# The last two expert tiles behind the loops, with the last turns between the products of the tile in front

### What is the reference?

```python
for e in range(E):
    mask = e_idx == e
    if not mask.any():
        continue
    h = np.maximum(xc[mask] @ w1[e], 0.0)
    y[mask] = gate_w[mask, None] * (h @ w2[e])
out[do_compute] = xc + y
```

### Which lines change?

Two tiles (`loop_end` and `last_tile = loop_end + 1`) now stand behind the loops in place of one; the loops run one iteration less. For these two TensorE works in another order: the first product of the last tile, the `he_hi` part of the second product of the tile in front, the turns of the last tile's `he`, the `he_lo` part of the tile in front, and then the second product of the last tile, which goes to a bank of its own (`y_last_ps`, the bank of `turn_ps`). `he_hi_free` tells ScalarE when it may overwrite `he_hi`. No gather is made in these two steps. In all iterations GpSimd no longer waits for a scatter's landing right behind it, but after it has issued the next gather (`stored`).

```diff
-        y_ps = psum[:, 2560:3072]
+        y_ps, y_last_ps = psum[:, 2560:3072], turn_ps
...
# GpSimd
                 ).then_inc(y_out, 16)
+
+            def stored(k):
                 wait_apart(pool, y_out, 16 * k + 16)
                 pool.sem_inc(y_free, 1)
...
                 wait_apart(pool, xe_turned, j + EARLY)
                 wait_apart(pool, kept, j)
                 fetch(j)
+
+                stored(j - 1)
                 keep(j)
...
-            with pool.Fori(0, last_tile) as j:
+            with pool.Fori(0, loop_end) as j:
                 fetch_next(j + 3)
                 store(j)
+            stored(loop_end + EARLY - 1)
+            store(loop_end)
+            stored(loop_end + EARLY)
             store(last_tile)
-            wait_apart(pool, rec_in, 16 * last_tile + 16 * 4)
+            stored(last_tile + EARLY)
+            wait_apart(pool, rec_in, 16 * loop_end + 16 * 4)
...
# ScalarE
-            with act.Fori(0, last_tile) as j:
+            with act.Fori(0, loop_end) as j:
                 out_ht(j + EARLY)
                 high_halves(j + 1)
                 out_he(j + EARLY + 1)
                 out_xe(j + EARLY + 2)
+            out_ht(loop_end + EARLY)
+            high_halves(last_tile)
+            out_he(last_tile + EARLY)
+            act.wait_ge(he_hi_free, 1)
             out_ht(last_tile + EARLY)
...
# VectorE
-            with dve.Fori(0, last_tile) as j:
+            with dve.Fori(0, loop_end) as j:
                 low_ht(j + EARLY)
                 low_halves(j + 1)
                 low_xe(j + EARLY + 2)
                 finish(j)
+            low_ht(loop_end + EARLY)
+            low_halves(last_tile)
+            finish(loop_end)
+
             low_ht(last_tile + EARLY)
-            finish(last_tile)
+            finish(last_tile, y_last_ps)
...
# TensorE
-            with pe.Fori(0, last_tile) as j:
+            with pe.Fori(0, loop_end) as j:
                 turn_he(j + EARLY)
                 first_product(j + EARLY + 1, place(j + 1))
                 turn_gathered(j + 2)
                 second_product(j + EARLY, place(j))
+            turn_he(loop_end + EARLY)
+            p_last = place(last_tile)
+            first_product(last_tile + EARLY, p_last)
+            pe.wait_ge(y_ready, loop_end + EARLY + 1)
+            p = place(loop_end)
+            second_high(loop_end + EARLY, p, y_ps).then_inc(he_hi_free, 1)
+
+            pe.wait_ge(ht_low, 2 * (loop_end + EARLY) + 2)
             turn_he(last_tile + EARLY)
-            second_product(last_tile + EARLY, place(last_tile))
+            second_low(loop_end + EARLY, p, y_ps)
+            second_high(last_tile + EARLY, p_last, y_last_ps)
+            second_low(last_tile + EARLY, p_last, y_last_ps)
```

More of the change, by code:

```diff
@@ L248, in routed_transformer_block @@
     tab_base, tab_p = sb("tab_base", [1, NTAB], I32), sb("tab_p", [1, NTAB], I32)
-    last_of = sb("last_of", [1, 1], I32)
+    loop_tiles = sb("loop_tiles", [1, 1], I32)
     tab_halves = sb("tab_halves", [1, NTAB], I32)
@@ L348, in routed_transformer_block @@
         he_done, he_out = sem("he_done"), sem("he_out")
+        he_hi_free = sem("he_hi_free")
         ht_turned, ht_out, ht_low = sem("ht_turned"), sem("ht_out"), sem("ht_low")
@@ L685, in _ @@
             pool.wait_ge(tab_ready, 1)
-            last_tile = number(pool, last_of[0:1, 0:1], MAXT + NE - 2)
-            with pool.Fori(0, last_tile) as j:
+            loop_end = number(pool, loop_tiles[0:1, 0:1], MAXT + NE - 3)
+            last_tile = loop_end + 1
+            with pool.Fori(0, loop_end) as j:
                 fetch_next(j + 3)
                 store(j)
+            stored(loop_end + EARLY - 1)
+            store(loop_end)
+            stored(loop_end + EARLY)
             store(last_tile)
-            wait_apart(pool, rec_in, 16 * last_tile + 16 * 4)
+            stored(last_tile + EARLY)
+            wait_apart(pool, rec_in, 16 * loop_end + 16 * 4)
         @block.scalar
@@ L875, in _ @@
             act.wait_ge(tab_ready, 1)
-            last_tile = number(act, last_of[0:1, 0:1], MAXT + NE - 2)
+            loop_end = number(act, loop_tiles[0:1, 0:1], MAXT + NE - 3)
+            last_tile = loop_end + 1
             high_halves(0)
@@ L1169, in tables @@
                 then(dve.tensor_copy(tab_p[:], c_e[:]))
-                then(dve.tensor_scalar(last_of[:], c_end[:, NE - 1:NE], 2.0, -1.0, ALU.max, ALU.add))
+                then(dve.tensor_scalar(loop_tiles[:], c_end[:, NE - 1:NE], 3.0, -2.0, ALU.max, ALU.add))
                 then(dve.tensor_scalar(c_h[:], c_e[:], 2.0, 2.0, ALU.mult, ALU.add))
@@ L1204, in low_halves, with mix, finish @@
                     low_half(h)
-            def mix(k, gate, x):
+            def mix(k, gate, x, src=y_ps):
                 dve.wait_ge(y_done, k + 2)
                 dve.wait_ge(y_free, k + 1)
-                dve.scalar_tensor_tensor(y_rows[:], y_ps, gate, x, ALU.mult, ALU.add).then_inc(y_ready, 1)
+                dve.scalar_tensor_tensor(y_rows[:], src, gate, x, ALU.mult, ALU.add).then_inc(y_ready, 1)
             def finish_early(i):
                 mix(i, rec_early[:, i, 1:2].bitcast(F32), xg_early[i][:])
-            def finish(j):
+            def finish(j, src=y_ps):
                 dve.wait_ge(kept, j + 1)
@@ L1217, in finish @@
                 x = x_keep[:, bass.ds(j % RING, 1), :].rearrange("p o d -> p (o d)")
-                mix(j + EARLY, gate, x)
+                mix(j + EARLY, gate, x, src)
             dve.sem_inc(y_ready, 1)
@@ L1247, in _ @@
             low_ht(2)
-            last_tile = number(dve, last_of[0:1, 0:1], MAXT + NE - 2)
+            loop_end = number(dve, loop_tiles[0:1, 0:1], MAXT + NE - 3)
+            last_tile = loop_end + 1
             low_halves(0)
@@ L1598, in turn_he, with second_high @@
                     last.then_inc(ht_turned, 1)
-            def second_product(k, p):
+            def second_high(k, p, dst):
                 h = 2 * p + 1
                 pe.wait_ge(w_split, h + 1)
-                pe.wait_ge(y_ready, k + 1)
                 for t in range(F2T):
@@ L1607, in second_product, with second_low @@
                     for part in range(2):
-                        pe.matmul(y_ps, he_hi[:, t, :], weights(h, part, DM * t), start=(t == part == 0), stop=False,
-                                  skip_group_check=True)
+                        mm = pe.matmul(dst, he_hi[:, t, :], weights(h, part, DM * t), start=(t == part == 0), stop=False,
+                                       skip_group_check=True)
+                return mm
+            def second_low(k, p, dst):
+                h = 2 * p + 1
                 for t in range(F2T):
@@ L1612, in second_product @@
                         pe.wait_ge(ht_low, 2 * k + t // 4 + 1)
-                    mm = pe.matmul(y_ps, he_lo[:, t, :], weights(h, 0, DM * t), start=False, stop=(t == F2T - 1),
+                    mm = pe.matmul(dst, he_lo[:, t, :], weights(h, 0, DM * t), start=False, stop=(t == F2T - 1),
                                    skip_group_check=True)
                 mm.then_inc(y_done, 1)
+            def second_product(k, p):
+                pe.wait_ge(y_ready, k + 1)
+                second_high(k, p, y_ps)
+                second_low(k, p, y_ps)
             pe.sem_inc(y_done, 1)
@@ L1635, in _ @@
             pe.wait_ge(tab_ready, 1)
-            last_tile = number(pe, last_of[0:1, 0:1], MAXT + NE - 2)
+            loop_end = number(pe, loop_tiles[0:1, 0:1], MAXT + NE - 3)
+            last_tile = loop_end + 1
             first_product(EARLY, place(0))
```

### What does the profiler show before the change?

One profiled execution on the slowest core, in us unless ns is written; L12 is line 12 of the kernel. 1 busy time (PEld: TensorE's weight loads), 2 busy tenths in 40 slices (PEclk: granted clock), 3 DMA queues, 4 the chain that ended last, 5 costly groups with the idle time before them and its releaser, 6 DMA issues.

```text
span 784.4 us, 14952 instructions
## 1 busy us (share of the span) xinstructions
PE 771.7 (98%) x4616; PEld 610.0 (78%) x4617; DVE 499.2 (64%) x1238; ACT 295.8 (38%) x738; POOL 250.6 (32%) x305
## 2 busy tenths in 40 slices
PE   7999999999999999999999999999999999999996
PEld 5666666656888888888888888889998888888885
DVE  6888878886343466756667576664658465665653
ACT  5777767774101121013111211112226165554642
POOL 5777776777850000002000200002221334323332
PEclk9999999999999999999999999999999999999999
DMA  9254344521347140001000010000171475665564
GB/s 186 75 119 113 82 110 111 119 58 41 108 54 3 19 156 1 0 1 54 0 0 0 0 54 1 1 0 1 55 222 59 136 238 200 217 198 199 176 219 144
DMA packets 88154, 69.27 MB, mean 88 GB/s; under 512 B 66962, under 2 KB 66962, under 8 KB 88104
## 3 DMA queue, kind: packets, MB, share of 16 engines
q1 hardware_dynamic: 83192, 62.93, 30.1%
q0 software_dynamic: 3696, 5.38, 2.3%
q10 hardware_dynamic: 1216, 0.30, 0.2%
HBM read 62.97 MB, written 8.84 MB: 92 GB/s over the span
## 4 chain that ended last, share of the span: by engine, by line
PE 85%; DMA 7%; issue 3%; DVE 2%; POOL 2%; POOLq 1%; ACT 0%; DVEq 0%
PE psum L1387 49%; PE psum L1357 6%; PE psum L1303 6%; PE psum L1333 6%; DMA xg<-out_dram,rec_next 4%; PE psum L1583 4%; DMA out_dram<-y_rows,rec_now 3%; PE psum L1608 3%; PE psum L1285 2%; PE psum L1588 2%; PE psum L1613 2%; PE psum L1434 1%; PE psum L1597 1%; DVE neg_max L913 1%; PE psum L1497 1%
## 5 line engine op out<-in xcount | busy, mean ns | idle before, releaser
L811 ACT ACTIVATE g<-psum 128x512 f32<-128x512 f32 (+1 forms) x80 | 44.4, 555 | 305.9 <-PE psum L1387 300.9
L1113 DVE TENSOR_TENSOR g<-psum,g 128x512 f32<-128x512 f32 (+1 forms) x80 | 51.0, 638 | 156.2 <-ACT g L811 154.5
L596 POOL DMA_INDIRECT lists<-rec,slot_i x18 | 19.2, 1069 | 330.5 <-DVE slot_i L1051 326.6
L571 POOL TENSOR_SCALAR probs<-probs,row_inv 128x384 f32<-128x384 f32 (+2 forms) x96 | 98.9, 1040 | 51.0 <-DVE row_inv L920 51.0
L1387 PE MATMUL psum<-x_hi,wi_hi 128*128 128x512 f32 x256 | 100.1, 391 | 0.0
L1387 PE MATMUL psum<-x_hi,wi_lo 128*128 128x512 f32 x256 | 99.7, 389 | 0.0
L1387 PE MATMUL psum<-x_lo,wi_hi 128*128 128x512 f32 (+1 forms) x256 | 99.6, 389 | 0.0
L714 ACT ACTIVATE probs<-psum,neg_max 128x576 f32<-128x576 f32 (+2 forms) x144 | 74.5, 526 | 31.4 <-DVE neg_max L913 30.0
L1143 DVE TENSOR_TENSOR we<-w_half,we x96 | 59.4, 692 | 33.8 <-ACT we L696 33.8
L913 DVE TENSOR_REDUCE neg_max<-psum 128x1 f32<-128x576 f32 (+2 forms) x144 | 63.0, 485 | 14.2 <-PE psum L1333 14.2
L696 ACT ACTIVATE we<-w_half (+1 forms) x112 | 60.1, 620 | 31.4 <-PE psum L1588 25.3
(11 more groups left out here) (239 smaller groups left out, 1499.0 us busy)
## 6 DMA issues: line engine op xcount, KB each, us to landing
w_half<-in_moe_w_dram SPq DMA_DIRECT2D x64, 512.0 KB
out_dram<-x_rows SPq DMA_DIRECT2D x18, 256.0 KB
q_rows<-in_q_dram SPq DMA_DIRECT2D x30, 144.0 KB, 3.0
k_rows<-in_k_dram SPq DMA_DIRECT2D x30, 144.0 KB, 3.4
v_rows<-in_v_dram SPq DMA_DIRECT2D x32, 128.0 KB, 2.3
w_raw<-in_moe_w_in_dram SPq DMA_DIRECT2D x16, 256.0 KB, 3.6
w_raw<-in_moe_w_out_dram SPq DMA_DIRECT2D x16, 256.0 KB, 2.6
wide_x<-w_rows SPq DMA_DIRECT2D x4, 256.0 KB, 4.6
```

Of the source, the lines that this page charges most:

```text
L571: pool.tensor_scalar(p, p, row_inv[:, j, m:m + 1], None, ALU.mult).then_inc(short_normed, 1)
L1113: dve.tensor_tensor(g_f, h_at(f, first, last), g_f, ALU.subtract).then_inc(g_done, 1)
```

### How fast was the old version?

| what | before |
|---|---|
| median of 3 runs (lowest to highest) | 786.96 us (786.84 to 787.45) |
| profiled execution, its own time | 786.07 us |
| its span | 784.4 us |
| TensorE busy | 771.7 us, 98% of the span |
| VectorE busy | 499.2 us, 64% |
| ScalarE busy | 295.8 us, 38% |
| GpSimd busy | 250.6 us, 32% |
| TensorE granted clock | 0.999 |

### What was expected?

The prediction took TensorE to bound the loops, so only the end could move: the last mix starts at 777.7 instead of 779.60, what follows is unchanged, 1.9 us (0.24%) less in sum, giving 785.0 us, between 784.2 and 786.2.

### What happened to the run time?

About level: a run takes 0.12% less time than it did.

| what | before | after |
|---|---|---|
| median, 20 runs each | 786.87 us | 785.87 us |
| lowest to highest | 786.0 to 789.01 us | 784.9 to 787.1 us |
| ratio, 95% interval | | 0.9988 (0.9982 to 0.9993) |
| profiled execution, its own time | 786.07 us | 787.1 us |
| its span | 784.4 us | 785.5 us |

A forecast was written before the change was run, and what follows sets the result against it.

The forecast's parts named there:

- What the kernel is bound by: Routed layer's loop: TensorE's groups follow without a gap, so GpSimd's later wait for a landing takes nothing there.
- TensorE's new order at the end: Behind the loops: without the 1.54 us wait for a mix, last product done at 777.3, about 1.1 us earlier.
- The turns of `he`: Between the products at the end: ScalarE's `he` is ready at 768.24, ahead of the turns at 768.9, 0.6 us spare.
- the rival: Behind the loops: gaps of 1.5 us each on ScalarE and TensorE, about 788.0 us; slower by over 0.2%: chance 0.06.
- The step that failed: Second-last scatter: takes 2.64 us, lands by 776.3, so `y_rows` is free about 1 us before the last product is done.
- the 12.6 us predicted: Last mix: starts at 777.7 instead of 779.60, where the first product of the last tile ends at 765.11.
- the forecast of a gain over 0.2%: Whole kernel: faster by over 0.2%, chance 0.62; within 0.2% had 0.32.
- A smaller term: Last mix: starts 0.4 us behind the last product, at 777.7.

### Why the time fell by 1.0 us and not by 1.9

**What the kernel is bound by.** It was predicted that TensorE bounds the loops and that awaiting a scatter's landing later costs nothing there. That held. TensorE was busy without a gap from 600 to 760 us in the kernel before and in the changed one. Scatters inside the loops (655 to 760 us) took longer to land with the later waiting, 4.4 us in the median against 3.2 before, and the time doesn't show it: with the end rearranged, but each landing awaited right behind its scatter, the kernel took 785.96 us, and with both parts 785.87 and 786.05 us.

**TensorE's new order at the end.** Predicted: the last product done about 1.1 us sooner. Measured from the end of the last tile's first product: 11.94 us instead of 13.22, so 1.28 us sooner. The wait of 0.51 us for the mix of the tile in front is gone, and so are the four turns of gathered rows, 0.35 us, which stood behind the first product and which no later tile needs. The turns of `he` never wait, and the rival, gaps in TensorE or ScalarE from the longer code behind the loops, priced at 1.5 us each, does not show. The nearest to it is a piece of 0.41 us in VectorE's queue ahead of the last mix, in place of 0.03 us.

**The step that failed.** The last mix overwrites `y_rows`, so it needs both the last product and the landing of the second-last scatter, which reads that buffer. The prediction took this landing over from the trace of before, 2.64 us, and concluded that `y_rows` would be free about 1 us before the last product is done. The scatter was indeed issued sooner, 8.56 us behind the first product instead of 11.42. But at that place 2 MB of expert weights are in flight, at 244 to 294 GB/s and 64 to 92% DMA share in the windows of its trace from 771 to 779. Its landing took 5.35 us in the first trace of the change and 4.33 us in the second. The last mix stayed bound by the landing and started 14.78 and 13.76 us behind the first product instead of the 12.6 us predicted; before it was 14.49 us. 2.64 us had been the landing at the end of that load: the scatter was issued only at 776.53, its bytes moved from 778.0 on, and by then the load had ended (DMA share 31% from 777 to 779). That the measured 785.87 us lies within the predicted 784.2 to 786.2 is owed to the width of that range and not to this step; the forecast of a gain over 0.2%, held the likeliest at 0.62, did not come (0.12%).

**The main cause, shown.** The measured gain is 1.0 us because the end of the kernel is set by the later of two paths, and only one of them got the whole saving. TensorE's path to the last product became 1.28 us shorter. The path over the second-last scatter to the free buffer stayed the longer one and now ends it, because a load of weights that nothing reads stretched the scatter's landing to 5.35 and 4.33 us, where it takes 2.6 us without that load. Three runs pin this down. The change without that weight load took 784.87 us: the scatter landed in 2.6 us, and the last mix started 12.63 us behind the first product, released by TensorE. That is the 12.6 us of the prediction, and a gain of 2.0 us over the 786.84 us of before in the same series. The change with the load, but with the last mix in a buffer of its own, took 784.55 us with the mix at 12.62 us (0.3 us of it are from behind the last scatter, for a cause not tried). And the later waiting for the landing, put alone into the kernel before, took 785.87 us: all that the whole change gains, without touching TensorE.

**Why the parts do not add.** The end alone, with each landing awaited right behind its scatter, saves 0.9 us (785.96 against 786.84, by medians; its interval, 0.9944 to 1.0018, is too wide to show it). The later waiting alone saves 1.0 us (785.87 against 786.9), both together 0.85 to 1.0 us. In the kernel before, the last mix was bound by the scatter path, 0.87 us behind what TensorE allowed (779.60 against 778.33 + 0.4). Either part shortens that path: the first drops the needless gather of the last step, the second issues it sooner. With the later waiting alone the mix is then bound by TensorE's old order, at 13.64 us; with the new order it is bound by the scatter under the load, at 13.76 us. The new order even makes the scatter 0.39 us later (8.56 against 8.17 us), since the tile in front now finishes behind eight turns of `he` instead of four of gathered rows. So of the 1.28 us from TensorE nothing is collected beyond what the later waiting gives alone. By one trace of each kernel (the second of the change) the last mix starts 0.65 to 0.85 us sooner than before, where the medians give 0.85 to 1.0; the 0.1 to 0.3 us between them are not explained.

**What the load costs.** Leaving it out of the kernel before gave 785.97 us, 0.87 us less, nearly as much as the 1.0 to 1.2 us in the changed kernel (784.87 against 785.87 and 786.05). Before, it held back the needless gather (4.4 us against 2.2 us without it), and the scatter stood behind that gather in GpSimd's program. After, it holds back the scatter itself. The change moved the cost from one DMA to another.

The Trainium skill, page "DMA: Bandwidth & Descriptors", section "Queues, rings and completion order", says that each DMA engine takes the queues it has work for in turn and changes only at packet borders. The traces agree with this in that the scatter, on the software queue, slows when the weight queue is busy: 3.8 to 5.4 us against 2.6. They do not show the turns themselves. The same page's section "Latency and other measured facts" puts the memory's access latency at 0.2 us on average and 2 us at high load. No run here tells which of the two makes up the added 1.2 to 2.8 us; that stays open.

**A smaller term.** The last mix was predicted 0.4 us behind the last product. Where two tiles stand behind the loops and TensorE releases the mix, it is 0.69 us (777.69 against 777.00, in the change without the load). The product came 0.2 us sooner than predicted, so the two errors nearly cancel, and it is by luck that the 12.6 us came out as predicted there.

### What carries over to other kernels?

When a transfer is moved to an earlier place, its duration has to be read at that place: look at the DMA share there, not at the row of the same transfer where it stood. Follow both paths into the last wait, that of the product and that of the buffer, before a saving on one of them is booked; where two small edits each give the same microsecond, try each alone. And look for loads that no engine reads: a loop over all experts went on filling `w_half` after its last reader and cost about 1 us at the end of either kernel.

### What did the runs show of the hardware?

A small scatter through GpSimd's queue (that queue moved 0.09 to 0.10 MB in the stretch) landed in 2.6 us with the weight queue still, in two traces, and in 3.8 to 5.4 us, in five traces, while 2 MB of weights were being loaded. Issued 1.5 us ahead of that load's end, in the kernel before, it took 2.64 us. The needless gather, for which that queue moved at most 0.03 MB, took 4.4 us under such a load and 2.2 us without.

In all five traces of kernels with two tiles behind the loops (the change twice, without the dead load, with its own buffer, the end alone), VectorE's queue shows an "issue" piece of 0.41 us between the wait and the last mix, where the kernels with one tile there (before, with and without the dead load, and the later waiting alone) have 0.03 us. The chain of the kernel before without the dead load:

```profile
779.38 0.13 DVEq L1212
779.51 0.03 issue
779.54 0.05 DVEq L1212
```

It stands behind the fulfilled wait, and so on the critical path. What it is was not tried.
